# Reordering the hand-over from a dense layer to routed experts in a fused attention and mixture-of-experts kernel

**Profile.** The page is one execution under the profiler, slowest core; times in us unless marked ns, Lnnn a source line. Parts: engine busy times, 40 slices in busy tenths (PEclk is TensorE's granted clock), DMA queues, the critical chain, the costliest instruction groups (busy, mean ns, idle before and its releaser), DMA issues.

```text
span 639.5 us, 9826 instructions
## 1 busy us (share of the span) xinstructions
PE 585.1 (91%) x2896; PEld 438.4 (69%) x2897; DVE 397.1 (62%) x642; ACT 279.8 (44%) x430; POOL 227.8 (36%) x164
## 2 busy tenths in 40 slices
PE   2789999999999999999999998958999999999984
PEld 0565565655656565888888887847887877877863
DVE  3757898888989847454557676665446654565420
ACT  1254554554545543333536337153445445544310
POOL 4278888798887883001002211110000010001010
PEclk9999999999999999999999999878999999999997
DMA  6788495775959530997000107336665675563100
GB/s 185 168 240 226 126 261 139 233 209 151 254 139 298 170 112 33 354 374 262 1 1 23 62 1 263 145 110 220 212 178 174 198 240 185 180 207 124 33 11 27
DMA packets 49146, 104.32 MB, mean 163 GB/s; under 512 B 7501, under 2 KB 10445, under 8 KB 49104
## 3 DMA queue, kind: packets, MB, share of 16 engines
q1 hardware_dynamic: 41536, 91.57, 46.4%
q10 hardware_dynamic: 5328, 5.91, 3.7%
q0 software_dynamic: 2240, 6.31, 2.5%
HBM read 52.15 MB, written 32.62 MB: 133 GB/s over the span
## 4 chain that ended last, share of the span: by engine, by line
PE 71%; issue 6%; ACT 6%; ACTq 5%; DVE 4%; DMA 3%; SPq 2%; DVEq 0%; POOL 0%; POOLq 0%
PE PS L539 10%; PE PS L527 5%; PE PS L507 4%; PE PS L528 4%; PE PS L612 3%; PE PS L570 3%; PE PS L702 3%; PE PS L572 3%; PE PS L571 3%; PE PS L722 3%; PE PS L613 3%; PE PS L614 3%; PE PS L704 3%; PE PS L703 3%; PE PS L723 3%
## 5 line engine op out<-in xcount | busy, mean ns | idle before, releaser
L1230 ACT ACTIVATE at_PT<-PS 128x384 f32<-128x384 f32 x192 | 84.6, 491 | 105.5 <-PE PS L528 104.9
L1482 POOL TENSOR_TENSOR at_acc<-at_acc,at_PT 128x768 f32<-128x768 f32 x64 | 108.0, 1687 | 10.7 <-ACT at_PT L1230 5.2
L803 DVE TENSOR_REDUCE sb_nm<-PS 128x1 f32<-128x768 f32 x96 | 90.2, 955 | 23.2 <-PE PS L507 18.8
L1160 DVE TENSOR_TENSOR at_W<-at_raw,at_W 128x2048 f32 (+1 forms) x28 | 63.0, 2288 | 62.0 <-ACT at_W L1310 59.1
L1541 POOL DMA_INDIRECT out<-at_yb,sb_to x16 | 15.8, 985 | 196.7 <-DVE at_yb L1172 196.7
L527 PE MATMUL PS<-at_A,at_B 102*128 102x384 f32 x192 | 75.1, 391 | 7.9 <-ACT at_PT L1230 7.9
L1310 ACT ACTIVATE at_W<-at_raw 128x2048 f32 (+1 forms) x32 | 59.9, 1908 | 48.7 <-issue 48.7
L539 PE MATMUL PS<-at_PT,at_V 128*64 128x385 f32 x384 | 68.9, 492 | 2.4 <-ACT at_PT L1230 2.4
L528 PE MATMUL PS<-at_A,at_B 128*128 128x384 f32 x192 | 67.0, 349 | 0.0
L722 PE MATMUL PS<-at_W,at_hTh 128*128 (+1 forms) x128 | 53.1, 415 | 12.8 <-DVE at_hTl L1189 7.6
L507 PE MATMUL PS<-at_B,at_A 76*128 76x384 f32 x192 | 57.6, 389 | 6.8 <-DMA at_B<-at_HB 4.8
(11 more groups left out here) (166 smaller groups left out, 1092.9 us busy)
## 6 DMA issues: line engine op xcount, KB each, us to landing
at_raw<-w SPq DMA_DIRECT2D x32, 1024.0 KB, 6.1
rows_by_expert<-at_blank SPq DMA_DIRECT2D x5, 2570.0 KB, 24.0
rows_by_expert<-at_empty SPq DMA_DIRECT2D x4, 1542.0 KB, 7.6
at_A<-at_H SPq DMA_DIRECT2D x32, 192.0 KB, 2.7
rows_by_expert<-at_empty SPq DMA_DIRECT2D x11, 514.0 KB, 4.6
at_B<-at_H SPq DMA_DIRECT2D x28, 192.0 KB, 3.6
at_stg<-w_solu SPq DMA_DIRECT2D x16, 256.0 KB, 4.2
at_XS<-rows_by_expert ACTq DMA_DIRECT2D x16, 256.0 KB, 2.6
```

Source lines behind the costliest of these rows:

```text
L803: dve.tensor_reduce(nm[:, col:col + 1], slot(h, j), AX.XY, ALU.max, negate=True).then_inc(s_nm, 1)
L1230: fn(PT[:, kt, g, 0:HALF], PS[:, STB + g, 0:HALF], ACT.Exp, scale=SCALE).then_inc(s_exp, 1)
L1482: pool.tensor_tensor(total, PT[:, 0, :, 0:HALF] if kt == 1 else total, PT[:, kt, :, 0:HALF], ALU.add).then_inc(s_acc, 1)
```

**Old kernel.**

- median of 3 runs: 638.51 us (637.33 to 639.87)
- profiled execution: time, span: 641.4 us, 639.5 us
- TensorE (PE) busy: 585.1 us, 91%
- VectorE (DVE) busy: 397.1 us, 62%
- ScalarE (ACT) busy: 279.8 us, 44%
- GpSimd (POOL) busy: 227.8 us, 36%
- mean granted TensorE clock: 0.977

**Task.**

```python
# attention: B, H, S, D = 2, 8, 768, 64; a key counts where its 6-bit hash equals the query's
x = attn_out.transpose(0, 2, 1, 3).reshape(1536, 512)
h = x @ w_in                                     # 512 -> 1024
e = np.exp(h - h.max(-1, keepdims=True))
solu = h * (e / (e.sum(-1, keepdims=True) + 1e-9))
ln = (solu - mu) / np.sqrt(var + 1e-6) * g_ln
x = ln @ w_out                                   # 1024 -> 512
logits = x @ w_gate                              # 8 experts
e_idx = np.argmax(logits, axis=1)
gate_w = softmax(logits)[n, e_idx]
eom = 1 / (1 + np.exp(-(x @ w_output_gate)))
for e in range(8):
    mask = e_idx == e
    out[mask] = gate_w[mask, None] * eom[mask, e, None] * (np.maximum(x[mask] @ w1[e], 0) @ w2[e])
```

**Change tried.** Slot 0's rows are now transposed and split before the last tile's transposes, and the first of the two banks of its `up` products goes ahead of the last projection. Its ReLU row is handled in two pieces, the second behind the last tile's gates. The second gates move behind the last roots, `ranks(3)` behind `turn_h(0)`, and `turn_rows(1)` behind all of `down(0)` and the register loads. On VectorE the low half of slot 0's hidden rows goes ahead of the table of base rows, and the loads of the slot flags (`rare_slots`) come later; on ScalarE one more weight chunk goes ahead of the row loads.

```diff
# TensorE (the function up is moved ahead of the loop, unchanged)
             for n in range(NT):
...
+                if n == NT - 1:
+                    turn_first()
                 if 0 < n < NT - 1:
                     turn_x2(n - 1, 1 - b)
                 turn_ln(n, b, n == 0)
                 if n == NT - 1:
                     turn_x2(n - 1, 1 - b)
+                    pe.wait_ge(w_low, 1)
+                    up(0, 0, 0, range(2))
+                    pe.wait_ge(w_low, 2)
+                    up(0, 0, 0, range(2, KB))
...
-            project(NT - 1, 1, range(2))
-            turn_first()
-            project(NT - 1, 1, range(2, FB))
+            project(NT - 1, 1, range(FB))
...
-            pe.wait_ge(w_low, 1)
-            up(0, 0, 0, range(2))
+            up(0, 1, 0, range(2))
             turn_x2(NT - 1, 1)
-            pe.wait_ge(w_low, 2)
-            up(0, 0, 0, range(2, KB))
+            up(0, 1, 0, range(2, KB))
             logits(NT - 1, 1)
-            up(0, 1, 0)
+            turn_h(0, True)
             ranks(3)
-            turn_h(0, True)
             pe.wait_ge(w_low, 3)
             down(0, 0, 0, True, range(4))
             pe.wait_ge(w_low, 4)
-            down(0, 0, 0, True, range(4, 6))
-            turn_rows(1, 1, False)
-            down(0, 0, 0, True, range(6, FB))
+            down(0, 0, 0, True, range(4, FB))
 
             when = rare_slots(pe)
             place = place_of(1, 2)
+            turn_rows(1, 1, False)
             up(1, 0, place)
# VectorE
             for n in range(NT):
                 b = n % 2
+                if n == NT - 1:
+                    dve.wait_ge(e_xh, 1)
+                    dve.tensor_tensor(xsl, PS[:, 1, :], words(xsh), ALU.subtract).then_inc(e_xtev, 1)
...
+            scales(3)
             weighs(2)
-            scales(3)
-            dve.wait_ge(e_xh, 1)
-            dve.tensor_tensor(xsl, PS[:, 1, :], words(xsh), ALU.subtract).then_inc(e_xtev, 1)
...
             weighs(3)
+            dve.wait_ge(e_evA, 1)
+            dve.wait_ge(x_sc[0], 16 * CLOSED)
+            dve.tensor_tensor(two_banks(hTl), PS[:, 2:4, :], two_banks(words(hTh)), ALU.subtract).then_inc(e_evD, 1)
...
             dve.tensor_copy(bai[:, :], off[:, :]).then_inc(r_base, 1)
-            dve.wait_ge(e_evA, 1)
-            dve.wait_ge(x_sc[0], 16 * CLOSED)
-            dve.tensor_tensor(two_banks(hTl), PS[:, 2:4, :], two_banks(words(hTh)), ALU.subtract).then_inc(e_evD, 1)
...
-            when = rare_slots(dve)
             dve.sem_inc(w_ready, 4)
             low_chunk(1, 1, 0)
             rows_turned(1, True)
             low_chunk(1, 1, 1)
             low_chunk(1, 1, 2)
             rows_turned(2, True)
+            when = rare_slots(dve)
             low_chunk(1, 1, 3)
# ScalarE
                 if n == 6:
                     gates(0)
-                if n == 10:
-                    gates(2)
+                if n == NT - 2:
+                    act.wait_ge(e_xt, 1)
+                    fn(xsh, PS[:, 1, :], ACT.Copy).then_inc(e_xh, 1)
             roots(3)
+            gates(2)
             high_chunk(0, 0, 3)
-            act.wait_ge(e_xt, 1)
-            fn(xsh, PS[:, 1, :], ACT.Copy).then_inc(e_xh, 1)
+            act.wait_ge(e_h, 1)
+            fn(hr[:, 0:512], PS[:, 0, :], ACT.Relu).then_inc(e_relu, 1)
             got_x2(NT - 1)
+            gates(3)
+            act.wait_ge(e_h, 2)
+            fn(hr[:, 512:1024], PS[:, 1, :], ACT.Relu).then_inc(e_relu, 1)
...
-            relus(0, True)
-            gates(3)
             act.wait_ge(e_t, 1)
             fn(two_banks(hTh), PS[:, 2:4, :], ACT.Copy).then_inc(e_evA, 1)
             high_chunk(1, 1, 0)
+            high_chunk(1, 1, 1)
             act.wait_ge(r_base, 1)
             act.wait_ge(x_sc[1], 16 * (NT - CLOSED))
             load_rows(1, 1, True)
             load_rows(2, 0, False)
             load_meta(1, 1, True)
-            high_chunk(1, 1, 1)
             rows_turned(1, False)
```

More of the change, by code:

```diff
@@ L657, in turn_first, with up @@
                 m.then_inc(e_xt, 1)
+            def up(s, g, place, part=range(KB)):
+                if g == 0:
+                    pe.wait_ge(e_xtev, s + 1)
+                    wait(pe, e_relu, 2 * s)
+                for k in part:
+                    x_k = slice(k * P, (k + 1) * P)
+                    high, low = [ds(place * PLACE + part + k * F + g * 512, 512) for part in (W1H, W1L)]
+                    mm(PS[:, g, :], xsh[:, x_k], W[:, high], start=(k == 0), stop=False)
+                    mm(PS[:, g, :], xsh[:, x_k], W[:, low], start=False, stop=False)
+                    m = mm(PS[:, g, :], xsl[:, x_k], W[:, high], start=False, stop=(k == KB - 1))
+                    if k == KB - 1:
+                        m.then_inc(e_h, 1)
             for n in range(NT):
@@ L693, in turn_rows @@
                 m.then_inc(e_xt, 1)
[L695 to L706, removed]
             def turn_h(s, first):
```

**After the run.** The edit hardly moved the run time (+0.22%).

Over 20 runs each, the changed kernel took 640.02 us (637.99 to 641.00) and the kernel before 638.16 us (636.86 to 640.65). The ratio is 1.0022, with a 95% interval of 1.0011 to 1.0032: a small loss, outside the range that was forecast.

What follows compares the result with a forecast made beforehand. Between the last token tile and slot 1, a serial chain, not TensorE's own work, was taken as the bound. Slot 1 starts about 2 us earlier and later slots, bound by TensorE, keep that: 638.5 - 2.0 = 636.5 us, range 634.2 to 638.8.

Steps and rivals of the forecast that it cites:

- ranking now waits behind the ReLU row and its transposes, which takes most of that back: Last tile's ranking: its later place was said to take back most of the gain from the 1.28 us table load.
- the load of the exponential's table: Table load for the exponential, 1.28 us, said to leave the serial chain after the last tile's logits.
- the front of the change: Twelve slot 0 products before the last projection: cost about 2.7 us, some 1.6 us filling idle time; logits about 2 us earlier.
- the last scatter would start 1.5 to 2 us earlier: Scatter between last ranking and slot 1: starts 1.5 to 2 us earlier, so slot 1 starts about 2 us earlier.
- The low clock in the last projection: Last projection, granted clock 0.50 at 400 to 405 us: a busier engine gives back about 2.9 us over 14 products.
- Slot 0's second products, forecast "about 4 us earlier": Slot 0's second products start about 4 us earlier, because the low half now precedes the base rows.
- The register loads in series: Before slot 1's transposes: about 2 us of register loads put in series that the 2.27 us pause used to overlap.

**Why the prediction was wrong.**

The forecast was 636.5 us, about 2 us less than before; the kernel took 640.02 us against 638.16 us, 0.22% more. **The main cause is the last ranking, put behind slot 0's ReLU row and its transposes.** With that one line put back and all else of the change kept, the kernel took 636.94 us, a ratio to before of 0.9983 (0.9964 to 1.0001) instead of 1.0022 (1.0011 to 1.0032).

- **The step that failed: "ranking now waits behind the ReLU row and its transposes, which takes most of that back".** The wait was seen, but it was set against one small gain, the load of the exponential's table (1.28 us) that leaves the chain, and so under-sized. In the changed kernel's trace the ranking starts 3.3 us later, counted from the softmax subtraction of the last tile, than with the line put back (24.6 against 21.3 us), and the last scatter 3.5 us later. The wait is a chain over two engines: the second piece of the ReLU row stands behind the gates on ScalarE, and the gates wait for VectorE's work on the logits, so TensorE idled 3.01 us; then the eight transposes took 1.97 us at the low clock level. With slot 0's first products (the front of the change) left behind the last projection and the late ranking kept, they took 1.09 us, after a pause of 0.69 us. So the front's saving turned into a pause: the ranking stood at 24.6 us with the front and without it.
- **The forecast said that the last scatter would start 1.5 to 2 us earlier and that slot 1 would inherit this.** The second half holds, the first does not. Against a second trace of the kernel before, of an execution of 637.97 us, the scatter starts 1.3 us later (28.2 against 26.9 us), and slot 1's rows landed only when slot 0's products were through (427.95 against 427.79 us).
- **The low clock in the last projection was taken as typical.** It was priced from one profile, at 14 products and 2.9 us; that trace shows 12 products and four transposes at the low level, 6.05 us in all for what takes about 3.2 us at the full clock (an estimate from the same trace), so the size holds and the count does not. The profiled execution took 641.4 us, over the highest of the 20 runs timed beside the change (640.65 us). In the second trace only six products ran at the low level, and the logits came 1.55 us earlier, with no change at all; that is about half of the 2.9 us. Against the first trace slot 1 did start 2.2 us earlier, as forecast (39.5 against 41.7 us), but the forecast took this off the median of 638.5 us and not off the 641.4 us of that execution; against the second trace (40.0 us) it is 0.5 us.
- **The front itself was right.** Slot 0's first bank of products ahead of the last projection, with only the halves of its rows moved along, took 636.39 us, a ratio of 0.9965 (0.9948 to 0.9982): the 2 us that were forecast. The reason differs from the one given: the logits came only 0.3 us earlier than in the second trace of before, and the ranking 1.5 us earlier, since twelve products no longer queued between the two. That the size agreed is in part luck.
- **Slot 0's second products, forecast "about 4 us earlier", brought slot 1 nothing.** They start 1.3 us earlier than in the second trace of before (28.6 against 29.9 us after the subtraction), and what follows them, slot 1, waits for its rows, not for them. The late ranking holds them up too: VectorE makes their low half behind the ranking's results, 27.3 us after the subtraction, and 25.9 us with the ranking put back.
- **The register loads in series were not the main loss.** They were priced at 2 us, for slot 1's transposes moved behind them. In the changed kernel's chain the rows landed at 427.95 us and the transposes began 0.94 us later, where the profile names no wait; with the transposes put back inside slot 0's products they began 0.04 us after their rows. So about 0.9 us there can be put down to the loads. Putting the transposes back alone did not help, 641.52 us (a ratio of 1.0042), because the rows were late and TensorE waited 2.66 us in the middle of slot 0's products.
- **The low clock for slot 1's first products is only half explained.** After the two pauses around the moved transposes (1.11 and 1.51 us) the granted clock was 0.66 at 430 to 435 us, and slot 1's products took 9.4 us up to slot 2's, against 7.8 us in the second trace of before. With the ranking alone put back the trace still shows 9.4 us; with ranking and transposes both put back it shows 7.8 us, at a clock of 1.00, but the median, 637.10 us, was no lower than with the ranking alone (636.94 us). What it costs over many runs stays open.

The span of the changed kernel's trace is 638.1 us, that of the second trace of before 636.1 us. Of these 2.0 us, 1.1 us lie ahead of the last tile's subtraction (391.51 against 390.41 us). No instruction that the change moves runs ahead of it, and it began at 390.31 us with the ranking put back but at 391.72 us with the front alone, the fastest kernel of all; so this part counts as spread between executions, not as an effect. The other 0.9 us is less than the 0.22% that the timed runs show, about 1.4 us; the two traces leave the rest of the loss unseen.

**What to carry to other kernels.**

Work moved into an idle gap pays only if the next serial chain (here logits, ranking, scatter, load) then starts as soon as its input is there; put nothing between two links of that chain that waits for another engine. Before a gap or a low clock is priced from a profile, compare the profiled execution's own time with the timed runs: where it lies outside them, part of what it shows may be that run alone, and a gain read from it must not be taken off the median of the others. And when a change bundles several moves, time the one with the clear mechanism alone.

**What the runs showed of the hardware.**

TensorE's clock fell to its low level (1.2 of 2.4 GHz) after pauses of quite different make-up: in the changed kernel after one of 3.01 us ahead of eight transposes, but also after two of 1.11 and 1.51 us with only four transposes between them. On one and the same kernel, the one before, the low level held for 12 products of the last projection in one execution and for six in another. The length of the last pause alone does not tell the level: with the ranking put back alone, the eight transposes took 1.97 us after pauses of 1.51 and 0.88 us with the four small ranking products between them; with slot 0's first products moved ahead and nothing else, they took 1.07 us directly behind the ranking, after the one pause of 1.51 us.

The Trainium skill, "TensorE: Matmul & The Clock Gate", section "HAM oscillation — how this bites in real kernels", describes how waits for data between stretches of matmuls send the engine back to the low clock, so that the next stretch starts slow; the traces here agree in kind, though the wait is for another engine and not for a DMA: 1.97 us for eight transposes behind the 3.01 us pause of the changed kernel, against 1.09 us behind 0.69 us where slot 0's first products stayed behind the last projection.
